# The next pair's halving maxima and first MAX8 placed between the last steps of a pair's merge on VectorE

### Which function is being tuned?

```python
# q, k, v: 4 batches, 8 heads, 576 tokens, 64 features, f32
scores = scale * np.matmul(q, k.transpose(0, 1, 3, 2))
kth = np.partition(scores, -32, axis=-1)[..., -32:-31]
scores = np.where(scores >= kth, scores, -1e9)
attn = softmax(scores)
x = (attn @ v), laid out as 2304 tokens x 512
# router: noisy logits, two experts per token; then for each expert e, h = relu(x @ w1[e]); out += weight * (h @ w2[e])
```

### What does the change do?

The halving maximum and the first MAX8 of a pair of tiles leave the head of that pair's work and stand in the tail of the pair before: both halving maxima ahead of `pick`, the MAX8 of lane 0 between `pick` and the reduction that makes `kth`, and the MAX8 of lane 1 behind that reduction. The first pair's four instructions stand ahead of the loop, and the last pair's tail has none. The instructions themselves, their number and their sizes are as before.

```diff
+            def fold_max(g, s):
+                dve.wait_ge(scores_copied, g + 1)
+                nc.vector.tensor_tensor(fold[:, s % FRING, 0, :], scores[:, s % RING, 0:HALF], scores[:, s % RING, HALF:S],
+                                        ALU.max).then_inc(folded, 1)
+            def first_eight(g, s):
+                dve.wait_ge(folded, g + 1)
+                nc.vector.max(top[:, s % BODY, 0:8], fold[:, s % FRING, 0, :]).then_inc(max_ready, 1)
             def body(i, first, last):
                 for c in range(QT):
...
-                    for g, s, a in lanes:
-                        dve.wait_ge(scores_copied, g + 1)
-                        nc.vector.tensor_tensor(fold[:, s % FRING, 0, :], scores[:, s % RING, 0:HALF], scores[:, s % RING, HALF:S],
-                                                ALU.max).then_inc(folded, 1)
-                    for g, s, a in lanes:
-                        dve.wait_ge(folded, g + 1)
-                        nc.vector.max(top[:, s, 0:8], fold[:, s % FRING, 0, :]).then_inc(max_ready, 1)
                     for n in range(ROUNDS - 1):
...
                         nc.vector.max(low[:, a, 9:17], fold[:, s % FRING, 1, :]).then_inc(low_chain[a], 1)
+                    more = not (last and c == QT - 1)
+                    if more:
+                        for g, s, a in lanes:
+                            fold_max(g + 2, s + 2)
                     for a in range(2):
                         dve.wait_ge(low_chain[a], low_done + LOW_STEPS)
                         dve.wait_ge(chain[a], done + STEPS)
                     nc.vector.tensor_tensor(pick[:, :, :], ..., low[:, :, :], ALU.min).then_inc(pick_ready, 1)
+                    if more:
+                        first_eight(lanes[0][0] + 2, lanes[0][1] + 2)
                     dve.wait_ge(pick_ready, QT * i + c + 1)
                     nc.vector.tensor_reduce(kth[:, 2 * c:2 * c + 2, :]..., pick[:, :, :], AX.X, ALU.max).then_inc(kth_ready, 2)
+                    if more:
+                        first_eight(lanes[1][0] + 2, lanes[1][1] + 2)
...
             dve.wait_ge(low_bound, 1)
+            for g in range(2):
+                fold_max(g, g)
+            for g in range(2):
+                first_eight(g, g)
             bodies(dve, body)
```

### What did one profiled run look like?

How to read it: one execution, slowest core, us unless ns; L and a number is a source line. 1 busy time by engine, 2 the same in 40 slices (tenths; PEclk the granted TensorE clock), 3 DMA queues, 4 the chain that set the end, 5 groups by cost and what they waited for, 6 DMA issues and landing times.

```text
span 1272.6 us, 22963 instructions
## 1 busy us (share of the span) xinstructions
PE 1084.5 (85%) x6629; PEld 911.0 (72%) x6630; DVE 858.8 (67%) x2640; ACT 681.1 (54%) x1391; POOL 535.9 (42%) x608
## 2 busy tenths in 40 slices
PE   5877777788877788777875799999999999999997
PEld 3666666677766676666764678787878787888886
DVE  6999999999999999999996842424242424242121
ACT  4777777777877777777776142424242424242221
POOL 5545455545545454545540213434343424352221
PEclk9899999999889998999997699999999999999999
DMA  6602201221022202220100452525252525221110
GB/s 196 220 10 57 56 27 32 57 57 40 19 56 57 57 5 54 56 57 26 32 20 10 145 187 73 180 70 177 70 177 68 175 68 175 69 61 60 59 60 1
DMA packets 78062, 97.79 MB, mean 77 GB/s; under 512 B 47839, under 2 KB 47839, under 8 KB 77986
## 3 DMA queue, kind: packets, MB, share of 16 engines
q1 hardware_dynamic: 67346, 66.12, 17.1%
q0 software_dynamic: 10320, 30.16, 7.3%
q10 hardware_dynamic: 320, 0.59, 0.2%
HBM read 79.80 MB, written 20.71 MB: 79 GB/s over the span
## 4 chain that ended last, share of the span: by engine, by line
DVE 50%; PE 28%; DMA 12%; issue 6%; POOL 2%; ACT 1%; DVEq 1%; POOLq 0%; ACTq 0%; SPq 0%
DVE work L774 14%; PE ps_o L1211 13%; DVE top L788 12%; PE ps_h L1185 10%; DMA out<-y_sb,out_rows 5%; DVE fold L783 5%; DVE low L792 4%; DVE low L780 4%; DVE fold L761 4%; DVE top L766 4%; DMA prev<-out,out_rows 4%; DMA xin<-x_dram,tile_rows 2%; PE ps_s L1196 2%; DVE pick L797 1%; PE ps_x L1168 1%
## 5 line engine op out<-in xcount | busy, mean ns | idle before, releaser
L1119 PE MATMUL ps_o<-vA,pT 128*128 128x128 f32 (+3 forms) x1600 | 228.2, 301 | 132.6 <-ACT pT L641 129.8
L1119 PEld LDWEIGHTS ps_o<-vA,pT 128*128 128x128 f32 (+3 forms) x1600 | 199.7, 195 | 162.1 <-ACT pT L641 161.9
L1211 PE MATMUL ps_o<-W,hh 128*128 x688 | 224.0, 397 | 4.7 <-DVE hl L972 4.7
L1185 PE MATMUL ps_h<-W,xh 128*128 (+1 forms) x688 | 224.6, 397 | 2.4 <-DVE xl L951 2.4
L461 POOL TENSOR_TENSOR fold<-fold 128x288 int32<-128x288 int32 x144 | 121.9, 865 | 164.8 <-DVE fold L761 164.8
L987 DVE SCALAR_TENSOR_TENSOR y_sb<-ps_o,slot_weight,prev 128x512 f32<-128x512 f32 x43 | 32.3, 751 | 226.4 <-DMA prev<-out,out_rows 114.5
L454 POOL TENSOR_TENSOR fold<-scores 128x288 int32<-128x288 int32 x144 | 114.9, 798 | 158.8 <-ACT scores L594 158.8
L788 DVE MAX8 top<-work 128x8 f32<-128x288 f32 x432 | 174.5, 445 | 0.0
L608 ACT ACTIVATE drop<-scores,kth 128x576 bf16<-128x576 f32 x142 | 109.3, 770 | 95.4 <-DVE kth L801 94.9
L727 ACT ACTIVATE hh<-ps_s 128x512 fp32r<-128x512 f32 x86 | 46.8, 596 | 203.7 <-PE ps_s L1196 199.8
L1093 PE MATMUL ps_p<-ident,expd 128*128 128x128 f32 (+1 forms) x720 | 151.8, 297 | 3.3 <-ACT drop L608 3.3
(11 more groups left out here) (159 smaller groups left out, 1865.6 us busy)
## 6 DMA issues: line engine op xcount, KB each, us to landing
raw<-w SPq DMA_DIRECT2D x16, 2048.0 KB, 9.6
q_raw<-q_t SPq DMA_DIRECT2D x64, 144.0 KB, 2.9
k_raw<-k_t SPq DMA_DIRECT2D x60, 144.0 KB, 2.9
out<-zeros SPq DMA_DIRECT2D x18, 256.0 KB
vA<-v SPq DMA_DIRECT2D x32, 128.0 KB, 2.6
x_dram<-o_fin SPq DMA_DIRECT2D x32, 128.0 KB, 2.1
prev<-out,out_rows POOLq DMA_INDIRECT x43, 3.4
out<-y_sb,out_rows POOLq DMA_INDIRECT x43, 2.8
```

The costliest lines, as they stand in the source:

```text
L1119: mm = nc.tensor.matmul(ps_o[a:z, 0:P], pT[0:rows, s % 2, c * P + a:c * P + z], vA[u][0:rows, h, c, :], start=(c == 0), stop=(c == KB))
L1185: mm = nc.tensor.matmul(ps_h[:, b, :], x[:, c, :], w, start=(c == 0 and k == 0), stop=(c == DC - 1 and k == 2))
L1211: mm = nc.tensor.matmul(ps_y[:, :], x[:, f, :], w, start=(f == 0 and k == 0), stop=(f == FC - 1 and k == 2))
```

### What were the times without the change?

| | before |
|---|---|
| time, median of 3 runs | 1274.41 us (1274.08 to 1274.81) |
| time of the profiled execution | 1274.3 us |
| its span in the trace | 1272.6 us |
| VectorE busy | 858.8 us (67%) |
| TensorE matmul busy | 1084.5 us (85%) |
| ScalarE busy | 681.1 us (54%) |
| GpSimd busy | 535.9 us (42%) |
| share of VectorE in the chain that ended last | 50% |

### What was predicted before the run?

The prediction took VectorE to bound the attention at 9.17 us a pair; 0.46 us saved over 71 pairs gave 33 us, less 2 to 4 us for stretches falling behind, hence 1244 us, range 1237 to 1257 us.

### What happened to the run time?

Faster: a run takes 0.92% less time than it did.

The changed kernel takes 1264.12 us in the median of 7 runs (1255.35 to 1268.29), against 1274.41 us in 7 runs of the kernel before (1273.17 to 1276.0). The ratio is 0.9908 with a 95% interval of 0.9887 to 0.9929: faster by 0.9%, a third of the 30 us that were forecast, and with a spread of 13 us where the kernel before spreads over 3. The profiled execution took 1255.73 us, one of the quicker ones; its span is 1254.0 us.

What follows compares the result with a forecast made beforehand.

Steps and rivals of the forecast that it cites:

- What bounds the kernel: In the attention, VectorE was taken to set the pace, one pair of tiles every 9.17 us, stopping regularly only in the merge.
- The two dependent steps and their price: In VectorE's merge, pick and reduction each wait for their predecessor to drain: about 0.28 and 0.18 us, 0.46 us a pair.
- Both waits should vanish, and no new neighbouring dependence arises: In the merge, folds (0.73 us) and a MAX8 (0.36 us) fill the gaps, gaining 33 us over 71 pairs.
- The deduction of 2 to 4 us: In heavy attention stretches, later kth and earlier-needed score copies make 8.7 us pairs fall behind, costing 2 to 4 us.
- The rival forecast: Loop from kth through drop, TensorE and score copy to fold holds every pair at 9.4 us, near 1291 us; slower: 0.04.

### Why the gain was a third of the forecast

The main cause: the change put VectorE's merge instruction (the pick, a minimum of two SBUF operands) right where GpSimd starts a subtraction of two SBUF operands, which the halving maxima (the folds) release. The two exclude each other, and each time VectorE loses this race, the pick takes 0.8 us instead of 0.19 on the path that sets the end. With that subtraction held back until the pick was through, and nothing else altered, the kernel took 1243.75 us instead of 1264.12; with GpSimd's sum and subtraction left out it took 1237.59 us. (The sum, of the two halves of a row, is GpSimd's other step for the same tiles, and in some pairs it holds the pick instead.)

- **What bounds the kernel: right.** VectorE set the pace of the attention before, 9.17 us for two tiles, and does after: it has no idle time between 200 and 300 us.
- **The two dependent steps and their price: right.** The forecast was that the pick waited about 0.28 us and the reduction about 0.18 us for the step before them to finish, 0.46 us a pair. Undisturbed pairs went from 9.17 to 8.67 us, that is 0.50. Over 71 pairs this is 35 us, and the kernel without GpSimd's sum and subtraction shows all of it: 1274.9 us for the kernel before, measured beside it, less 1237.59 is 37 us. Of these some 2 us are collisions that the kernel before already had (below). The Trainium skill, "VectorE: DVE Perf Modes", section "The DRAIN you can't avoid", says that the next operation starts once the pipe is empty, and that one which isn't held starts earlier. The traces fit: independent MAX8 follow each other 0.36 us apart though one takes 0.44, and only the dependent step waited.
- **"Both waits should vanish, and no new neighbouring dependence arises": this step failed.** It looked at dependences on VectorE alone. The waits vanished, but the halving maxima also raise a semaphore that GpSimd waits for, and their new place moved GpSimd's answer too: before, it began 0.20 us ahead of two MAX8; now it begins 0.21 us ahead of the pick. MAX8 and MATCH_REPLACE8 take the same time beside it (0.44 us); the pick does not. In a profiled execution of 1255.73 us 20 lost races cost 12.4 us (17 of them to the subtraction, three to the sum) and lengthened folds 5.1 us; in one of 1274.05 us 46 lost races cost 28.8 us (33 and 13) and folds 5.3 us. Less these, the two spans are 1236.5 and 1238.2 us, so between these two executions nearly all the difference is the number of lost races.
- **The deduction of 2 to 4 us for ScalarE, TensorE and the score copies falling behind: not what was missing.** After the first fold of the program VectorE waited 0.1 us for score copies in the execution of 1255.73 us and 1.9 us in that of 1274.05 us; without GpSimd's sum and subtraction it waited 0.3 us. The rival forecast, a loop through ScalarE and TensorE that holds every pair at 9.4 us, didn't come about: the undisturbed pairs took 8.67 us.
- **The warning was there to be read.** In the kernel before, one pick took 0.52 us and one 0.81, and two folds took over 1 us instead of 0.44, 2.2 us in all, each beside GpSimd's sum of the halves. The mean over all picks hid them.

The Trainium skill, "SBUF — State Buffer", section "Who interferes with whom", states that a VectorE instruction with two SBUF inputs contends with a GpSimd instruction that reads SBUF, for a pair of ports that only one can hold, and that one with a single input, outside the modes that use both ports, does not. The traces agree: two-input folds and picks are lengthened, MAX8 and the reduction are not (0.43 to 0.48 and 0.16 to 0.19 us throughout). That it is these ports, and not something else that the two share, no run here shows. The page has the first to issue win. Here the start recorded for GpSimd was 0.2 us earlier in pairs that VectorE won and in pairs that it lost, and both starts lie within the second of the two folds, so the recorded starts don't tell which of the two came first.

What tips the race in a single pair stays open in part. Where GpSimd was still busy as the first fold of a pair began, and held that fold up, the pick lost every time (12 of 12 such pairs in the execution of 1255.73 us, 14 of 14 in that of 1274.05 us); in the other pairs it went both ways, and the traces don't show why. That the held-back subtraction still leaves 6 us over the kernel without sum and subtraction (1243.75 to 1237.59) fits the five picks and 12 folds that its trace shows lengthened, 6.6 us, but no run took the sum of the halves away alone.

### What carries over to other kernels?

When an instruction moves, follow the semaphore that it raises: the other engine's work moves with it, and it may now run beside something that it slows. Before placing a short two-input VectorE instruction, see what GpSimd does in that stretch; if it reads two SBUF tensors, hold it with one more wait until the short instruction is through, which gained 20 us here. A kernel whose time starts to scatter while the one before did not may have been given a race, as here, and the lengths of single instructions, not idle times, showed where.

### What did the runs show of the hardware?

- The two-input VectorE and GpSimd instructions of this kernel exclude each other for a whole instruction: a pick of 0.19 us takes 0.8 us when it waits for one subtraction, and 0.41 us when it arrives 0.36 us later and waits for the rest of it. All 66 long picks of the two traces of the changed kernel end 0.05 to 0.06 us after a GpSimd instruction does.
- The loser's wait is booked as its own busy time: VectorE 100% busy with 371 instructions in one window of 100 us, and 99.94% with 357 in the next.
- The outcome of a close race is not fixed: the same program lost 20 picks in one execution and 46 in another, 1255.73 against 1274.05 us.
